# Fused attention and two FFNs on one core: the remainder's division moves to GpSimd, a weight rounding to ScalarE, and the tokens are cut into blocks anew

## The edit

- The remainder of the first FFN's gate, g_lo = (P - Q g_hi) Y, was written by VectorE from PSUM. Now VectorE's `rest` writes P - Q g_hi to SBUF (SQ), and GpSimd multiplies it by Y. The PSUM bank is free after `rest`.
- The casts of the second FFN's up and down weights to fp32r (eight, in the first block's chunks) move from VectorE to ScalarE; those of w_down2 begin a chunk later.
- The blocks are 3 tiles and eleven times 4: 12 blocks.
- The fold is done in five pieces of 2, 2, 4, 4, 4 chunks; before in seven of 1, 1, 2, 2, 2, 4, 4.
- The next block's v is transposed behind chunks 7 and 10 (before: 0 and 12), and VectorE makes its remainder ahead of the polynomial of that chunk, no longer behind it. VectorE's fold remainder comes after the second gate, no longer before.

```diff
-    ENDS = 2
-    inner, rest = divmod(TILES - 2 * ENDS, BT)
-    tiles_of = [ENDS] + [BT] * inner + [rest] * (rest > 0) + [ENDS]
+    FIRST = 3
+    inner, rest = divmod(TILES - FIRST, BT)
+    tiles_of = [FIRST] + [BT] * inner + [rest] * (rest > 0)
-    V_BEHIND = 0, 12
+    V_BEHIND = 7, 10
-    W_SLOTS = 0, 5
+    W_SLOTS = 0, 6
-    PIECES = [1, 1, 2, 2, 2, 4, 4]
+    PIECES = [2, 2, 4, 4, 4]
...
 # wait_bank, before TensorE writes a bank again
-            wait_chunk(engine, g1_lo_done, (t, j))
+            wait_chunk(engine, rest_done, (t, j))
...
 # GpSimd
+            def quotient_lo(blk, j):
+                w = width(blk)
+                wait_chunk(pool, rest_done, (blk, j))
+                nc.gpsimd.tensor_tensor(g1_lo[:, j % 4, 0:w], SQ[:, j % 4, 0:w], Y[:, j % 2, 0:w], ALU.mult)\
+                  .then_inc(g1_lo_done, 1)
...
                     if exists(t):
                         if y:
                             wait_chunk(pool, product_done, y)
                         q_body(t, j)
+                    if y:
+                        quotient_lo(*y)
+                    if x := stage(t - 1, j - SHIFT2):
+                        g2_split(*x)
                     if isinstance(t, int) and t == 0:
                         for k in (1, 2):
                             if W_SLOTS[k - 1] <= j < W_SLOTS[k - 1] + 4:
                                 weight_lo(k, j - W_SLOTS[k - 1])
-                    if x := stage(t - 1, j - SHIFT2):
-                        if y and not exists(t):
-                            wait_chunk(pool, product_done, y)
-                        g2_split(*x)
...
 # ScalarE
-                wait_chunk(act, rest_done, back(t, j, 4))
+                wait_chunk(act, g1_lo_done, back(t, j, 4))
                 nc.scalar.activation(SQ[:, j % 4, 0:w], h, ACT.Square, scale=root_b1).then_inc(q_done, 1)
...
+            def weight_hi(k, part):
+                hi = (None, wu2_hi, wd2_hi)[k][:].rearrange("p a b -> p (a b)")
+                cols = slice(part * QUARTER, (part + 1) * QUARTER)
+                act.wait_ge(wb_in[part], 16 * (k + 1))
+                nc.scalar.activation(hi[:, cols], w_raw_b[:, cols], ACT.Copy).then_inc(split_hi, 1)
...
                     if u2:
                         c2(*u2)
+                    if isinstance(t, int) and t == 0:
+                        for k in (1, 2):
+                            if W_SLOTS[k - 1] <= j < W_SLOTS[k - 1] + 4:
+                                weight_hi(k, j - W_SLOTS[k - 1])
...
 # VectorE
-                nc.vector.tensor_copy(hi[:, cols], w_raw_b[:, cols]).then_inc(split_hi, 1)
...
             def rest(blk, j):
-                p = H1[:, bank(place(j)), 0:w]
                 wait_chunk(dve, product_done, (blk, j))
-                nc.vector.scalar_tensor_tensor(p, p, A0, SQ[:, j % 4, 0:w], ALU.add, ALU.subtract)\
-                  .then_inc(rest_done, 1)
-            def quotient_lo(blk, j):
-                w = width(blk)
-                wait_chunk(dve, rest_done, (blk, j))
-                nc.vector.tensor_tensor(g1_lo[:, j % 4, 0:w], H1[:, bank(place(j)), 0:w], Y[:, j % 2, 0:w], ALU.mult)\
-                  .then_inc(g1_lo_done, 1)
+                nc.vector.scalar_tensor_tensor(SQ[:, j % 4, 0:w], H1[:, bank(place(j)), 0:w], A0, SQ[:, j % 4, 0:w],
+                                               ALU.add, ALU.subtract).then_inc(rest_done, 1)
...
                 for j in range(J):
-                    if isinstance(t, int) and t == 0:
-                        if j - 1 in PIECE_AT[:-1]:
-                            fold_split(PIECE_AT.index(j - 1) + 1)
-                        if W_SLOTS[0] <= j < W_SLOTS[0] + 4:
-                            weight_hi(1, j - W_SLOTS[0])
-                        if W_SLOTS[1] <= j < W_SLOTS[1] + 4:
-                            weight_hi(2, j - W_SLOTS[1])
                     if j == LAG_DOWN1 and exists(t - 1):
                         yT_split(t - 1)
                     if u2 := stage(t - 1, j - SHIFT2):
                         gate2(*u2)
-                    x = stage(t, j - LAG_DIVIDE)
-                    if x:
+                    if isinstance(t, int) and t == 0 and j - 1 in PIECE_AT[:-1]:
+                        fold_split(PIECE_AT.index(j - 1) + 1)
+                    if x := stage(t, j - LAG_DIVIDE):
                         quotient_hi(*x)
                         product(*x)
                         rest(*x)
+                    if j in V_BEHIND and exists(t) and exists(t + 1):
+                        vT_split(t + 1, V_BEHIND.index(j), 1 - par)
                     if exists(t):
                         horner_2(t, j)
-                    if x:
-                        quotient_lo(*x)
-                    if exists(t):
                         horner_1(t, j)
-                        if j in V_BEHIND and exists(t + 1):
-                            vT_split(t + 1, V_BEHIND.index(j), 1 - par)
```

More of the change, by code:

```diff
@@ L80, in tokens_of @@
         else:
-            rows = dram[bass.ds(t * W - (W - ENDS * P), m * P), :]
+            rows = dram[bass.ds(t * W - (W - FIRST * P), m * P), :]
         return rows.rearrange("(p i) c -> p i c", p=P)
```

## What the kernel has to compute

```python
qn = q / (norm(q, axis=1) + 1e-6);  kn = k / (norm(k, axis=1) + 1e-6)
a = softmax(kn.T @ qn / tau)                  # 256 x 256
x = v @ a                                     # 6016 x 256
h = x @ w_in1                                 # 6016 x 2048
g = (a0 + a1*h + a2*h**2 + a3*h**3) / (1 + |b0|*|h| + |b1|*h**2 + 1e-6)
y = g @ w_out1                                # 6016 x 256
h = y @ w_in2
out = (h * clip(h + 3, 0, 6) / 6) @ w_out2
```

## The kernel as it stood

| | before |
|---|---|
| median of 3 runs | 1186.88 us (1186.14 to 1187.18) |
| the profiled execution: time / span | 1186.91 / 1185.0 us |
| busy PE / DVE / ACT / POOL | 1145.6 / 988.8 / 891.8 / 519.1 us |
| share of the span | 97% / 83% / 75% / 44% |
| chain of waits that ended last | PE 82%, DVE 1% |

### Its profile

One profiled execution on the slowest core, in us unless ns is written; L12 is line 12 of the kernel. 1 busy time (PEld: TensorE's weight loads), 2 busy tenths in 40 slices (PEclk: granted clock), 3 DMA queues, 4 the chain that ended last, 5 costly groups with the idle time before them and its releaser, 6 DMA issues.

```text
span 1185.0 us, 18887 instructions
## 1 busy us (share of the span) xinstructions
PE 1145.6 (97%) x6362; PEld 993.8 (84%) x6362; DVE 988.8 (83%) x1578; ACT 891.8 (75%) x1576; POOL 519.1 (44%) x436
## 2 busy tenths in 40 slices
PE   7887899999999999999999999999999999999998
PEld 6765687888888888888888888888888888999998
DVE  6679899988888888888888988888888888888882
ACT  6556788877777877877777877877777877777874
POOL 2144344444444444444444444444444444444444
PEclk9879899999999999999999999999999999999999
DMA  9730000000000000000000000000000000000000
GB/s 322 277 128 19 1 2 18 10 19 1 19 7 12 19 1 20 19 1 19 18 1 20 19 1 19 19 1 19 19 1 15 19 1 9 19 1 1 19 2 24
DMA packets 16267, 34.35 MB, mean 29 GB/s; under 512 B 1825, under 2 KB 6177, under 8 KB 15905
## 3 DMA queue, kind: packets, MB, share of 16 engines
q1 hardware_dynamic: 16160, 33.04, 7.8%
HBM read 26.87 MB, written 6.16 MB: 28 GB/s over the span
## 4 chain that ended last, share of the span: by engine, by line
PE 82%; DVE 1%; ACT 0%; issue 0%; POOLq 0%; POOL 0%; ACTq 0%
PE H L360 14%; PE H L362 13%; PE H L361 13%; PE OP L484 7%; PE OP L486 7%; PE OP L488 7%; PE YP L361 6%; PE YP L360 6%; PE YP L362 6%; PE H L400 1%; ACT o_tok L625 0%; DVE R L795 0%; POOLq L85 0%; DVE yT_lo L802 0%; POOL g_lo L330 0%
## 5 line engine op out<-in xcount | busy, mean ns | idle before, releaser
L324 POOL TENSOR_TENSOR SQ<-SQ,AB 128x512 f32<-128x512 f32 (+2 forms) x208 | 247.1, 1188 | 605.3 <-ACT SQ L579 510.2
L330 POOL TENSOR_TENSOR g_lo<-R,g_hi 128x512 fp32r<-128x512 f32 (+2 forms) x208 | 247.1, 1188 | 24.0 <-ACT g_hi L610 21.7
L577 ACT ACTIVATE AB<-H,absb 128x512 f32<-128x512 f32 (+2 forms) x208 | 134.3, 646 | 161.6 <-PE H L362 160.4
L751 DVE TENSOR_TENSOR T<-T,H 128x512 f32<-128x512 f32 (+2 forms) x208 | 132.0, 635 | 121.2 <-ACT T L585 120.8
L484 PE MATMUL OP<-wd_hi,g_hi 128*128 128x256 f32 x752 | 212.1, 282 | 0.8 <-POOL g_lo L330 0.4
L486 PE MATMUL OP<-wd_lo,g_hi 128*128 128x256 f32 x752 | 211.7, 281 | 0.0
L488 PE MATMUL OP<-wd_hi,g_lo 128*128 128x256 f32 x752 | 209.6, 279 | 0.0
L360 PE MATMUL H<-vT_hi,wf_hi 128*128 128x512 f32 (+2 forms) x416 | 158.2, 380 | 14.1 <-DVE g_lo L789 9.9
L360 PE MATMUL YP<-g_hi,wd_hi 128*128 128x512 f32 (+2 forms) x416 | 160.8, 387 | 6.9 <-DVE g_lo L789 6.9
L604 ACT ACTIVATE R<-H 128x512 f32<-128x512 f32 (+2 forms) x208 | 116.0, 558 | 57.8 <-PE H L362 56.0
L362 PE MATMUL H<-vT_hi,wf_lo 128*128 128x512 f32 (+2 forms) x416 | 157.4, 378 | 0.0
(11 more groups left out here) (83 smaller groups left out, 2253.0 us busy)
## 6 DMA issues: line engine op xcount, KB each, us to landing
qk<-in_q SPq DMA_DIRECT2D x23, 256.0 KB, 7.3
qk<-in_k SPq DMA_DIRECT2D x23, 256.0 KB, 8.0
v_raw<-in_v SPq DMA_DIRECT2D x10, 512.0 KB, 3.2
out<-o_tok SPq DMA_DIRECT2D x10, 512.0 KB, 2.6
w_raw_b<-in_moe_w_out SPq DMA_DIRECT2D x8, 512.0 KB, 5.7
w_raw_a<-in_moe_w_in SPq DMA_DIRECT2D x1, 2048.0 KB, 13.3
w_raw_b<-in_moe_w_in SPq DMA_DIRECT2D x4, 512.0 KB, 6.7
v_raw<-in_v SPq DMA_DIRECT2D x2, 256.0 KB, 8.1
```

The source lines that it names most:

```text
L324: nc.gpsimd.tensor_tensor(SQ[:, j % 4, 0:w], SQ[:, j % 4, 0:w], AB[:, j % 2, 0:w], ALU.add)\
L330: nc.gpsimd.tensor_tensor(g2_lo[:, j % 4, 0:w], R[:, j % 4, 0:w], g2_hi[:, j % 4, 0:w].bitcast(fp32), ALU.subtract).then_inc(g2_lo_done, 1)
L577: nc.scalar.activation(AB[:, j % 2, 0:w], h, ACT.Abs, scale=absb[:, 0:1])
```

## On the chip

The edit saved 0.5% of the run time.

| | before | after |
|---|---|---|
| median, same chip | 1186.88 us (5 runs) | 1181.23 us (1179.94 to 1181.60, 5 runs) |
| ratio, 95% interval | | 0.995 (0.9939 to 0.9962) |
| profiled execution: time / span | 1186.91 / 1185.0 us | 1181.6 / 1179.4 us |
| busy PE / DVE / ACT / POOL | 1145.6 / 988.8 / 891.8 / 519.1 us | 1140.6 / 877.7 / 880.1 / 749.6 us |

A forecast was written before the change was run, and what follows sets the result against it. The prediction took TensorE to bound all but the ends. It summed first block 11, work leaving later blocks -11.3, block two -9, and fold and last block 2.2 to -7 us: 1,180.5 us, range 1,174 to 1,187.5.

The forecast's parts named there:

- The middle unchanged, GpSimd's third operation free there: Middle: TensorE stays busy; GpSimd holds three operations of 1,188 ns, about 3.6 of 5.67 us per chunk, so no change.
- The first block's loop: First block: Y, its square, g_hi, product, GpSimd's sum, next Y; plain chunks go from 2.69 to 3.4 us at three tiles.
- Chunks with a weight remainder 4.4 us, set by GpSimd's load: First block's former cast chunks, 4.56 us before: GpSimd limits them with two operations of about 0.95 us and a 2.4 us remainder.
- the first block 65 us for 54: First block: eight chunks of 4.4, eight of 3.4 and 3 us for folds; 11 us added, 11.3 us leaves later blocks.
- The doubled first fold adds 1.2 us: At the start: the doubled first fold was taken to add 1.2 us.
- The second block gains 9 us: Block two: VectorE's 4.36 us per chunk, first chunks near 6, gives way to TensorE's 4.96 with three tiles behind; 9 us gained.
- The last block costs about 1 us more: At the end: the wider last block adds about 1 us of copy and store.
- The way to the other side: Chunks 7 and 10: v's remainders ahead of VectorE's polynomial delay TensorE 0.6 us each in eleven blocks; about 1,193 us; slower 0.10.

## Review

### Why the prediction was right

The prediction, made from the profile of the kernel before, was 1,180.5 us in a range of 1,174 to 1,187.5; measured are 1181.23 us, a ratio of 0.995 (0.9939 to 0.9962). The main cause of the 5.65 us is the second block. TensorE bounds the middle and neither gains nor loses there. In the second block it had waited for VectorE, 6.7 us in six waits, and VectorE had set the pace of the plain chunks at 4.36 us. After the change 3.2 us of waiting are left, all at the beginning, and the later chunks run at TensorE's own pace, 4.9 us with one tile more behind them. Counted to the third block's first g_hi the block gains 8.3 us, of which 1.0 falls due just behind that point, so 7.3 us are real.

The whole sum, from the first g_hi of each block: the first block starts 3.1 us later; it costs 8.3 us more and takes 11.3 us of work from the later ones, a gain of 3.0; the second gains 7.3; 1.0 is given back behind the last matmul (4.04 us for 3.07) and 0.7 in between, which the traces do not assign. That makes -5.5 us, and the profiled executions differ by 5.6 in span.

The forecast of the time is better than its terms. The first block was forecast 0.3 us to the good and gave 3.0; the start was forecast 1.2 us late and was 3.1; the second block was forecast 1.7 us too good. These misses, 2.7 us one way and 3.6 the other, nearly cancel, which is luck. The forecast also stands 0.7 us above what its own sum gives (1186.9 - 7.1 = 1179.8), with no reason stated.

Point by point:

- **The middle unchanged, GpSimd's third operation free there.** Right: TensorE is busy 648.09 of 650 us for 648.74, and most whole blocks last 90.3 to 90.6 us in both. The price of a GpSimd operation was read low: 1,188 ns is a mean over three widths, and at 512 elements one takes 1.27 to 1.30 us. GpSimd holds 3 x 1.28 us of 5.61 per chunk, which still leaves room.
- **The first block's loop stays and takes 3.4 us at three tiles.** Right: plain chunks take 3.42 to 3.46 us.
- **Chunks with a weight remainder 4.4 us, set by GpSimd's load; the first block 65 us for 54.** This step failed in part. The lengths were both 2 to 5 us short and the difference, 11 us, too large: 67.3 for 59.0 is 8.3 us. The chunks take about 4.8 us by GpSimd's timeline. GpSimd's three operations, 1.00, 1.00 and 2.38 us, make the forecast's 4.4; the rest is GpSimd's wait for VectorE, since VectorE's product, with both operands in SBUF, does not end before GpSimd's long instruction does: 1.92 us for 0.56. With the remainder cut in four, the product took 0.97 us, but GpSimd then had no idle left and the chunk took 5.0 us.
- **The doubled first fold adds 1.2 us.** Mis-sized: the first chunk's g_hi comes 3.1 us later. The old fold sizes with three tiles gave 2.3 us, the new fold sizes with two tiles 2.7 us, so both the wider first piece and the wider first block seem to delay the start. Five kernels that share both scatter from 70.1 to 71.6 us, so the parts are known no finer than that.
- **The second block gains 9 us.** Right in kind, and 1.7 us too large: 75.1 us before and 11.3 for the half tile more, against 78.1, make 8.3 us, and 7.3 without what falls due behind the marker. Part of it is not VectorE's pace as such: in its first 15 us the granted clock was 0.77 before and 0.89 after. The reason given was six operations on VectorE and three tiles behind the block. Each does it without the other: with the new blocks alone, seven operations on VectorE, its chunks settle at 4.91 us and the kernel takes 0.9966 of the time before; with all but the new blocks they take 4.22 us for 4.36 and the kernel 0.9962. The two gains overlap: this block is 6.8 and 4.7 us shorter with one part each (the half tile taken off as above), and 8.3 with both. So the sum of two partial gains would have promised too much.
- **The last block costs about 1 us more.** Right: 0.97.
- **The way to the other side, 13 us lost to the remainders of v ahead of the polynomial.** It did not come: whole blocks are as long as before. But the move of v is perhaps not free. With v transposed behind chunks 0 and 12 again, and its remainder behind the polynomial, the kernel took 0.9928, 1179.05 us (four executions). That is 2.3 us below a kernel timed on the same chip whose ratio was the change's, 0.995: the change with each weight remainder in four instructions. The difference lies in the first two blocks, not in every block as the prediction had it. In the first, 0.8 us, most of it in the chunk behind which v is transposed. In the second it is one chunk, 5.19 us in the change against 4.22, in which TensorE had waited 1.88 us and then ran at a granted clock of 0.70 on average. That chunk is no proof against v: with the casts back on VectorE, and v where the change has it, the same waits were followed by full clock and a chunk of 4.20 us.

What each part is worth inside the change: with the eight casts back on VectorE the kernel took 0.9987 (0.9977 to 0.9997), with the division back on VectorE 0.9977 (0.9968 to 0.9987), for the change's 0.995. Undoing either takes more than half of the gain by the ratios, and the intervals do not say which weighs more. The prediction gave the casts no term of their own, only the pace of the chunks that they stand in. Undoing the division costs 1.5 to 3 us, though the second block then still ends at TensorE's pace. Of that, 1.1 us is in the second block, where TensorE waits 2.0 us more, half of it for a PSUM bank, which is then free only behind g_lo, and half for VectorE's remainder of y. 1.5 us is in the first. Whether VectorE's load or the bank's later release costs it stays open; no run parts them. Neither does any run undo the sizes of the folds alone, the later casts of w_down2 or the new order of VectorE's fold remainder and second gate.

### What to carry to other kernels

Where one engine bounds the long middle, a change is worth what it does to the first blocks, and there the blocks' widths and the engines' loads act on the same wait: find which of the two makes the bounding engine the limit, and do not add the gains. In the filling stage, keep VectorE's operations on SBUF alone away from long GpSimd instructions. A cast whose place is free is better on ScalarE, which took 1.06 us for it each time, where VectorE took 0.68 to 2.65. In the steady middle the same product was never held: it took 0.69 us throughout, with GpSimd's three operations beside it. Time every part of a bundle alone, and look at the granted clock before a difference of a microsecond is given to the edit: the fastest kernel here, with v put back, owes part of its lead to a chunk at full clock.

### What the runs showed of the hardware

- VectorE's operations on SBUF alone wait for GpSimd's running instruction to end: the product took 1.92 us for 0.56 beside a remainder of 1,024 elements, 0.97 beside four of 256, and a cast 2.65 us for 0.68. Operations with one operand in PSUM kept their time: g_hi took its usual 0.62 us at 75.04, in the midst of the remainder of 74.82 to 77.20. The Trainium skill, SBUF — State Buffer, "Who interferes with whom", states that a VectorE instruction with two SBUF inputs contends with a GpSimd instruction that reads SBUF, and that one with at most one SBUF input outside the 2-port modes does not. The trace agrees for the product and for g_hi. A cast has one SBUF input; by that section it can enter a 2-port mode, in which whoever issues first keeps the other out for the whole instruction. The 2.65 us agree. It cuts both ways, as that section has it: a cast that started first (97.84 to 98.76 us) was followed by a remainder of 2.83 us for 2.38.
- A GpSimd instruction has a price of its own: four of 256 elements took 3.14 us and one of 1,024 took 2.38, 0.25 us for each one more.
- TensorE's granted clock fell to an average of 0.70 from 145 to 150 us in the changed kernel, a mix of 1.2 and 2.4 GHz, after its waits of 1.03 and 1.88 us at the start of the second block. Matmuls of 512 columns then took 0.63 us for 0.40. The waits alone do not decide it. With waits of 1.02 and 1.87 us in that place (casts back on VectorE) it stayed at 1.00, with 1.04 and 1.87 (remainder in four) it fell, and with 0.73, 1.35 and 0.28 (v back) it stayed at 1.00. What decides is open.
